# One-core recurrence, router, experts and output network: embedding loaded by element and normalised in the routing, three clamps on VectorE, unread transposes on TensorE

### What is the reference?

```python
# recurrence over 4 x 8 heads, 768 steps, head size 48
f = 1 / (1 + exp(-f_logit))
state = f[..., t, :, None] * state + k_t (outer) v_t;  y_t = q_t @ state
x = y as 3072 tokens x 384
# router, 8 experts, one per token
xn = x / (norm(x) + 1e-6);  en = expert_emb / (norm(expert_emb) + 1e-6)
logits = xn @ en.T / tau;  expert = argmax;  gate = softmax value of it
out[token] = gate * (relu(x @ w1[e]) @ w2[e])          # 384 -> 1024 -> 384
# second network on all tokens
a = x @ w1;  b = x @ w2;  h = (a * b) @ w3;  y = h @ w_out   # 384 -> 1024 -> 384
```

### Which lines change?

The loop over further slots takes them in pairs, so that a count of eight has four trips to skip and not seven, and the table rounds the count up to an even number. The eight embedding norms are no longer worked out at the start: the raw embedding goes into `pick` by eight loads of 384 single elements each, and a second copy by three loads of 1,024 elements, which is squared and summed after the last tile; the logits are multiplied by the inverse norms in the routing. The zero rows are stored after the first four stages of the loop. The first three clamps are made on VectorE, the constants for the routing are made by GpSimd in steps 2 and 3, and tile 0's copy of q is moved ahead of an exponential on ScalarE. TensorE gets 32 transposes of the unit matrix that nobody reads. Slot 0 waits for two fewer of the low parts of w3 @ w_out at its start. Group 0 does two first-half products before the second halves. The last p_lo of each group is made on VectorE. Six scatters, not four, go ahead of the gathers. The diff, cut:

```diff
-SLOTS = E + (NTOK - 1) // SW
+SLOTS = E + 2 * -(-((NTOK - 1) // SW) // 2)
-        sp.wait_ge(pads_done, 3)
-        for i in range(SUB):
-            sp.dma_start(xs_dram[NTOK + i * P:NTOK + (i + 1) * P, :], zero_rows[:]).then_inc(zero_out, 16)
...
+        sp.wait_ge(pick_done, 1)
+        for h in range(H):
+            sp.dma_start(pick[h % 2 * HP:h % 2 * HP + D, h // 2, 2 * D:],
+                         emb[:, h * D:(h + 1) * D].rearrange("e d -> d e"), allow_slow_non_contiguous=True
+                         ).then_inc(emb_in, 16)
...
         four(1)
+        sp.dma_start(tau_sb[:], tau).then_inc(small_in, 16)
+        for k in range(KD):
+            sp.dma_start(en_t[:, k, :], emb[:, k * P:(k + 1) * P].rearrange("e p -> p e"),
+                         allow_slow_non_contiguous=True).then_inc(emb_turned, 16)
+        sp.wait_ge(pads_done, 3)
+        for i in range(SUB):
+            sp.dma_start(xs_dram[NTOK + i * P:NTOK + (i + 1) * P, :], zero_rows[:]).then_inc(zero_out, 16)
...
-        with sp.Fori(E, SLOTS) as t:
-            with sp.If(t < slots):
-                slot(t)
+        with sp.Fori(0, (SLOTS - E) // 2) as m:
+            with sp.If(m * 2 + E < slots):
+                with sp.Fori(0, 2) as u:
+                    slot(m * 2 + E + u)
...
         def before_clamp(i, r):
             pool.wait_ge(f_landed[r % 4], (i - r % 4) * 4 + 16)
-            need(pool, lg_done, i if isinstance(i, int) and i == 2 else i - 1)
+            need(pool, lg_done, i if isinstance(i, int) and i == 3 else i - 1)
...
+        def whole_constants():
+
+            pool.memset(ones[:], 1.0)
+            alone(pool.memset(restart[:], 1.0))
+            alone(pool.memset(restart[:, :, 0:1], 0.0))
+
...
+        def counted_constants():
...
         def step(s, r):
-            if (i := tile_of(s, 3, 2)) is not None:
+            if (i := tile_of(s, 3, 3)) is not None:
                 before_clamp(i, r + 3)
             if (i := tile_of(s, -2)) is not None:
                 decay(i, r + 2)
-            if (i := tile_of(s, 3, 2)) is not None:
+            if (i := tile_of(s, 3, 3)) is not None:
                 clamp(i, r + 3)
             if (i := tile_of(s, 1)) is not None:
                 scale_q(i, r + 1)
+            if isinstance(s, int) and s == 2:
+                whole_constants()
+            if isinstance(s, int) and s == 3:
+                counted_constants()
 
 
...
-        for i in range(4):
+        for i in range(6):
             scatter(i)
         pool.wait_ge(x_stored, 16 * NT)
         pool.wait_ge(ids_done, 1)
         for k in range(SUB):
             gather(k)
-        for i in range(4, NT):
...
-            for f in range(KF):
+            for f in range(KF - 1):
                 low_product(g * KF + f)
...
+        def warm(n):
+
+            for _ in range(n):
+                pe.transpose(b_x[:, 0:P], ident[:], ident[:])
...
+            if isinstance(s, int) and s < 0:
+                warm({-3: 14, -2: 0, -1: 10}[s])
             if (i := tile_of(s, 0)) is not None:
                 scores(i, r)
             if (i := tile_of(s, 2)) is not None:
                 cumulate(i, r + 2)
             if (i := tile_of(s, -1)) is not None:
                 if isinstance(i, int) and i == 0:
-                    pe.wait_ge(en_done, 1)
+                    pe.wait_ge(emb_in, 16 * H)
                 rows_and_logits(i)
             if (i := tile_of(s, 1)) is not None:
                 if isinstance(i, int) and i == 0:
                     pe.wait_ge(pads_done, 1)
+                    warm(8)
                 turn_qk(i, r + 1)
-                if isinstance(i, int) and i == 0:
-                    turn_emb()
             if (i := tile_of(s, 0)) is not None:
                 if isinstance(i, int) and i == 0:
                     pe.wait_ge(blank_done, 1)
...
+        pe.wait_ge(en_sq_done, 1)
+        pe.matmul(b_x[:, P:P + KD * E], ones[:], en_sq[:].rearrange("p k e -> p (k e)"), start=True, stop=True
+                  ).then_inc(en_sums, 1)
         pe.transpose(b_x[0:1, 0:P], least_e[:], ident[:]).then_inc(least_turned, 1)
...
                     need(pe, mT_act if k < 2 else mT_dve, t * 2 if k < 2 else t)
+                    if isinstance(t, int) and k == 0:
+                        pe.wait_ge(w34_lo_done, KF)
...
-        pe.wait_ge(w34_lo_done, KF)
+        pe.wait_ge(w34_lo_done, KF - 2)
         slot(0)
...
         def group(g):
-            for f in range(KF):
+            if isinstance(g, int):
+                pe.wait_ge(m0l_done, slots)
+                pe.wait_ge(wl_done, slots * KF + 1)
+                up(g, 0, 0)
+                pe.wait_ge(wl_done, slots * KF + 2)
+                up(g, 1, 0)
+                pe.wait_ge(xl_done, slots * KD + KD)
+                pe.wait_ge(wl_done, slots * KF + KF)
+                up(g, 0, 1).then_inc(ab_done, 1)
+                up(g, 1, 1).then_inc(ab_done, 1)
+            for f in range(2 if isinstance(g, int) else 0, KF):
                 need(pe, pr_done, g * KF + max(f - 1, 0))
-                if isinstance(g, int):
-                    pe.wait_ge(wl_done, slots * KF + (f + 1))
-                    if f == 0:
-                        pe.wait_ge(m0l_done, slots)
-                elif f == 0:
+                if f == 0:
                     pe.wait_ge(ml_done, g)
-                for acc, half in ((b_a[f % 2], 0), (b_b[f % 2], 1)):
-                    if isinstance(g, int) and f == 0 and half:
-                        pe.wait_ge(xl_done, slots * KD + KD)
-                        pe.wait_ge(wl_done, slots * KF + KF)
-                    for k in range(KD):
-                        w = [slice(f * DM + k * P, f * DM + (k + 1) * P), slice(k * FF + f * P, k * FF + (f + 1) * P)][half]
-                        mm = three(acc[:], w_hi[:, half, w], w_lo[:, half, w], m_hi[:, k, :], m_lo[:, k, :],
-                                   k == 0, k == KD - 1)
-                mm.then_inc(ab_done, 1)
+                up(g, f, 0)
+                up(g, f, 1).then_inc(ab_done, 1)
...
-                        pe.wait_ge(pl_done, g * KF + (f + 1))
+                        if f < KF - 1:
+                            pe.wait_ge(pl_done, g * (KF - 1) + (f + 1))
+                        else:
+                            pe.wait_ge(last_pl_done, g + 1)
...
+            if isinstance(s, int) and s == -1:
+                copy_qT(0, 0)
...
-        act.activation(rt[:, 64:64 + NT], nsq[:], ACT.Sqrt).then_inc(norm_done, 1)
+        act.activation(rt[:, 64:64 + NT + E], nsq[:], ACT.Sqrt).then_inc(norm_done, 1)
...
+            if (i := tile_of(s, 3, 1)) is not None:
                 low_logs(i, r + 3)
+            if isinstance(s, int) and s == -3:
+                first_clamp(2)
...
         dve.memset(b_y[:], 0.0).then_inc(blank_done, 1)
+        first_clamp(0)
+        first_clamp(1)
         dve.memset(yT[:], 0.0).then_inc(blank_done, 1)
         dve.wait_ge(masks_done, 3)
         dve.tensor_copy(upto_r[:], upto[:])
-        first_clamp(0)
-        first_clamp(1)
         dve.tensor_copy(pick[:, :, 0:2 * D].rearrange("p j (g d) -> p j g d", g=2),
                         ident[:].rearrange("p (g d) -> p g d", g=2)[:, :, 0:D].unsqueeze(1).to_broadcast([P, NP, 2, D]))
-        dve.wait_ge(emb_step, 2)
-        link(dve.tensor_scalar_add(emb_n[:, 2:3], emb_n[:, 1:2], EPS_NORM))
-        dve.reciprocal(emb_n[:, 3:4], emb_n[:, 2:3]).then_inc(emb_step, 1)
+        dve.memset(pick[:, :, 2 * D:], 0.0).then_inc(pick_done, 1)
         low_logs(0, 0)
-        dve.wait_ge(emb_step, 3)
-        dve.wait_ge(blank_done, 2)
-        dve.tensor_scalar(emb_pad[:, :, 0:D], emb_sb.rearrange("p (h d) -> p h d", h=H), emb_n[:, 3:4], None, ALU.mult)
-        dve.tensor_scalar(emb_sq, emb_sb, emb_n[:, 3:4], None, ALU.mult).then_inc(emb_step, 1)
-        low_logs(1, 1)
-        dve.wait_ge(small_in, 16)
-        link(dve.reciprocal(rtau[:], tau_sb[:]))
         dve.wait_ge(pads_done, 2)
         steps(dve, step)
 
         dve.wait_ge(const_done, 1)
+        dve.wait_ge(small_in, 16)
+        dve.reciprocal(rtau[:], tau_sb[:])
+        dve.wait_ge(emb_turned, 16 * KD)
+        dve.tensor_tensor(en_sq[:], en_t[:], en_t[:], ALU.mult).then_inc(en_sq_done, 1)
 
         for r in range(RING):
             dve.wait_ge(last_landed[r], 16 * (NT // RING))
         dve.tensor_reduce(least_e[:], e_all[:].rearrange("p i j -> p (i j)"), AXX, ALU.min).then_inc(least_done, 1)
+        dve.wait_ge(en_sums, 1)
         dve.wait_ge(least_turned, 1)
+        dve.tensor_reduce(nsq[:, NT:NT + E], b_x[:, P:P + KD * E].rearrange("p (k e) -> p e k", k=KD), AXX, ALU.add)
...
+        scale_e = rt[:, 128 + NT:128 + NT + E].unsqueeze(1).to_broadcast([P, NT, E])
         link(dve.tensor_scalar(rt[:, 160:160 + NT], rt[:, 128:128 + NT], rtau[:, 0:1], None, ALU.mult))
-        link(dve.tensor_tensor(L, raw_logits[:], by_tile(rt[:, 160:160 + NT]), ALU.mult))
+        link(dve.tensor_tensor(Lx, raw_logits[:], scale_e, ALU.mult))
```

(124 more changed lines are left out.)

### What did one profiled run look like?

One profiled execution on the slowest core, in us unless ns is written; L12 is line 12 of the kernel. 1 busy time (PEld: TensorE's weight loads), 2 busy tenths in 40 slices (PEclk: granted clock), 3 DMA queues, 4 the chain that ended last, 5 costly groups with the idle time before them and its releaser, 6 DMA issues.

```text
span 748.2 us, 13666 instructions
## 1 busy us (share of the span) xinstructions
PE 724.1 (97%) x4832; PEld 645.6 (86%) x4832; DVE 322.1 (43%) x528; ACT 281.4 (38%) x520; POOL 211.7 (28%) x246
## 2 busy tenths in 40 slices
PE   5999999999999999999999989999999999999995
PEld 3999999956699999999999978988988989889885
DVE  6777776647437546556465531211212112112110
ACT  6666666434135535445354332212123022121220
POOL 7656666307720000000000003214133052141341
PEclk9999999999999999999999999999999999999998
DMA  8787885254478435355244340000000010000001
GB/s 253 195 231 218 257 241 145 66 163 137 149 234 228 133 120 168 93 159 165 88 136 148 116 150 0 1 11 32 1 23 20 0 42 0 11 32 0 25 18 42
DMA packets 78542, 79.51 MB, mean 106 GB/s; under 512 B 20688, under 2 KB 66776, under 8 KB 78512
## 3 DMA queue, kind: packets, MB, share of 16 engines
q1 hardware_dynamic: 75184, 68.88, 31.4%
q0 software_dynamic: 3328, 10.25, 3.8%
HBM read 64.09 MB, written 15.02 MB: 106 GB/s over the span
## 4 chain that ended last, share of the span: by engine, by line
PE 71%; issue 16%; POOL 10%; ACT 1%; DVE 0%; DMA 0%; POOLq 0%; DVEq 0%
PE bank L773 9%; PE bank L775 9%; PE bank L774 9%; POOL p_lo L596 7%; PE b_a L773 6%; PE b_a L774 6%; PE b_a L775 6%; PE b_a L633 4%; PE bank L642 3%; PE bank L673 3%; POOL out L601 3%; PE bank L682 3%; PE bank L662 3%; PE bank L743 3%; PE b_a L743 3%
## 5 line engine op out<-in xcount | busy, mean ns | idle before, releaser
L596 POOL TENSOR_TENSOR p_lo<-prod,p_hi 128x512 fp32r<-128x512 f32 x48 | 61.4, 1285 | 430.2 <-ACT p_hi L1017 430.2
L1014 ACT COPY a_sb<-b_a 128x512 f32<-128x512 f32 x48 | 28.2, 587 | 224.4 <-PE bank L775 224.4
L1348 DVE TENSOR_TENSOR prod<-bank,a_sb 128x512 f32<-128x512 f32 x48 | 33.2, 691 | 165.9 <-ACT a_sb L1014 165.9
L978 ACT ACTIVATE h_hi<-b_a 128x432 fp32r<-128x432 f32 x64 | 34.0, 532 | 119.5 <-PE b_a L775 119.5
L1313 DVE SCALAR_TENSOR_TENSOR h_lo<-b_a,h_hi 128x432 fp32r<-128x432 f32 x64 | 38.8, 606 | 90.8 <-ACT h_hi L978 90.8
L773 PE MATMUL bank<-h_hi,w_hi 128*128 128x432 f32 x192 | 70.1, 365 | 0.1
L773 PE MATMUL b_a<-x_hi,w_hi 128*128 128x432 f32 x192 | 68.9, 359 | 1.2 <-DVE w_lo L1244 1.2
L1244 DVE TENSOR_TENSOR w_lo<-w_raw,w_hi 128x768 fp32r<-128x768 f32 x72 | 67.4, 956 | 6.0
L775 PE MATMUL b_a<-x_hi,w_lo 128*128 128x432 f32 x192 | 68.7, 358 | 0.0
L774 PE MATMUL b_a<-x_lo,w_hi 128*128 128x432 f32 x192 | 68.7, 358 | 0.0
L775 PE MATMUL bank<-h_hi,w_lo 128*128 128x432 f32 x192 | 68.7, 358 | 0.0
(11 more groups left out here) (199 smaller groups left out, 1430.9 us busy)
## 6 DMA issues: line engine op xcount, KB each, us to landing
w_raw<-sets SPq DMA_DIRECT2D x80, 192.0 KB, 3.3
w_raw<-sets SPq DMA_DIRECT2D x40, 384.0 KB, 3.8
ring_all<-qkvf SPq DMA_DIRECT2D x24, 384.0 KB, 4.0
xs<-x_sorted SPq DMA_DIRECT2D x9, 772.0 KB, 5.9
ring_f<-qkvf SPq DMA_DIRECT2D x24, 192.0 KB, 4.2
ring_all<-qkvf SPq DMA_DIRECT2D x24, 192.0 KB, 3.5
x_recurrence<-x_all SPq DMA_DIRECT2D x24, 192.0 KB, 3.6
w_sb<-w_t SPq DMA_DIRECT2D x8, 512.0 KB, 5.0
```

What stands on the lines that cost most here:

```text
L596: pool.tensor_tensor(p_lo[:, f, :], prod[:, f % 2, :], p_hi[:, f, :].bitcast(F32), ALU.subtract).then_inc(pl_done, 1)
L978: act.activation(h_hi[:, f % 2, 0:SW], b_h[f % 2][:, 0:SW], ACT.Relu).then_inc(hh_done, 1)
L1014: act.copy(a_sb[:, f % 2, :], b_a[f % 2][:]).then_inc(as_done, 1)
L1348: dve.tensor_tensor(prod[:, f % 2, :], b_b[f % 2][:], a_sb[:, f % 2, :], ALU.mult).then_inc(pr_done, 1)
```

### How fast was the old version?

| what | value |
|---|---|
| median of three runs | 750.49 us |
| the profiled execution | 749.98 us, span 748.2 us |
| TensorE matmuls busy | 724.1 us, 97% of the span |
| VectorE, ScalarE, GpSimd busy | 322.1, 281.4, 211.7 us |
| granted TensorE clock, 40 slices | tenths: 9 in all but the last, which has 8 |
| DMA | 79.51 MB, mean 106 GB/s; first six slices 195 to 257 GB/s |
| expert layer matmuls `b_a<-x_hi,w_hi` | x192, that is 24 in each of eight slots |
| matmul `b_a<-m_hi,w_hi` 128x512 | mean 395 ns |
| GpSimd p_lo, 128x512 | x48, mean 1285 ns |
| VectorE prod, 128x512 | x48, mean 691 ns |
| TensorE's waits for GpSimd's p_lo | 1.5 us in total, 6 times, longest 0.2 us |
| load of `e_all`, 2.0 KB as 512 elements | median 2.5 us to landing |
| store of zero rows, x4, 193.0 KB each | median 6.9 us to landing |

### Faster or slower?

Run time went down by 0.83%.

The changed kernel takes 743.92 us (median of four runs, 743.43 to 744.31) against 750.40 us for the kernel before on the same chip: ratio 0.9917, 95% interval 0.9898 to 0.9935. That is 6.5 us less. 8.6 were predicted, and the time lies inside the range. The times of the kernel before fall in two groups, and three of its four here are in the longer one (750.32 to 751.17 us); against its one shorter time, 748.64 us, the changed kernel gains 4.7 us. The two profiled executions have spans of 748.2 and 742.0 us, 6.2 us apart, and the two traces say where.

A forecast was written before the change was run, and what follows sets the result against it. TensorE, 97% busy, was taken to bound the kernel, so only gaps and slow stretches could be won. 3.5 + 1.1 + 2.5 + 2.0 - 0.5 = 8.6 us gave 741.9; predicted 741.8 us, range 738.8 to 746.0.

The forecast's parts named there:

- The start: Start of the kernel: tile 0's scores near 11.5 us at full pace; gain 3.5 us, estimated between 1 and 5.
- The load of tile 4's f: At the start: a clamp's load, earlier now but behind 3,072 single elements, keeps the second tile from coming at will.
- the strongest way to slower: Element loads serialise, TensorE waits until about 28 us, later three with zero rows starve the ring: about 756 us; slower 0.03.
- Slot 0: At slot 0: TensorE's wait of 1.16 us goes, counted as 1.1 us gain.
- Group 0: Ahead of group 0: fewer skipped trips give 1.0 us, slow matmuls behind the gap 1.5 us more.
- the first term: Ahead of group 0: seven skipped trips make the 2.36 us idle, about 0.34 us each; three fewer give 1.0 us.
- The second term: Behind the gap at group 0: slow matmuls (0.77 and 0.63 us) may go with the shorter gap, 1.5 us.
- The groups: In each group: the wait for two p_lo in a row on GpSimd goes; six gaps with refill give 2.0 us.
- The routing: Before the flag: squares, a small matmul and an added reduction cost 0.5 us; added routing operations hide behind w3 @ w_out.

The follow-up runs named there:

- two other versions with the same order of loads: The changed kernel with the last p_lo of each group back on GpSimd, 747.07 us, and the changed kernel with single loop trips back, 746.72 us.

### Why was the prediction right, and which terms were not?

The change made the kernel 6.5 us faster (743.92 against 750.40 us, ratio 0.9917, interval 0.9898 to 0.9935). The main cause is in the last part of the kernel. Between the profiled executions, the entry of the second network lost an idle time of 2.36 us on TensorE, made by skipped loop trips, and the slow matmuls behind it (3.8 us), and the six groups lost a wait for GpSimd each (0.49 us a group, 3.0 in all). The rebuilt start won 4.6 us and gave back 5.2. About 1.5 of the 6.5 us, the slow matmuls, hang on the clock having fallen there in the kernel before, whose profiled run and three of whose four times lie in the longer of its two groups of times (750.2 to 751.2 us, the other being 747.6 to 748.7). The forecast was faster, by 8.6 us, and held; its terms held as follows.

**The start: 3.5 us, between 1 and 5, was forecast; 4.59 came, and did not stay.** The reasoning, that the embedding's norm, two table loads and half pace go, was right. Tile 0's scores were expected near 11.5 us and stand at 11.74; tile 1's moved from 21.19 to 16.60. Most of it is TensorE's pace. Without the unread transposes, in a version with the later stall removed, tile 1 came at 20.32 us, and the kernel took 741.75 us and not 739.26. So the earlier clamps and the missing embedding work are worth 0.9 us at tile 1. The transposes add 1.7 to 3.7, as tile 1 stood between 16.60 and 18.62 us in the six executions with them: in all six the sixteen matmuls of tile 0 ran at full pace, in two of them the first real matmul did already. The load of tile 4's f was expected to hold the second tile back; GpSimd did wait 2.81 us for it, but TensorE did not. The Trainium skill, page "TensorE: Matmul & The Clock Gate", section "Part 1: The HAM clock gate", says that the throttled state is the default and that activity releases it. The durations agree (2.08 and 1.16 us for tile 0's sixteen matmuls without and with the transposes). The granted clock does not show it: it reads 1.00 in these stretches in either case.

**The step that failed: the moved loads and stores were put into the strongest way to slower, and at nothing into the sum.** The prediction named that "the later three with the zero rows starve the ring" and gave it only a place among the unlikely. It happened in the profiled execution, once, between tiles 7 and 8. All four timed runs have a mean granted clock of 0.993 or 0.994, where the versions without the stall have 0.995 to 0.998, so it probably happened in each. Tau, three loads of 1,024 single elements and four stores of zero rows hold the issuing queue from 41.57 to 48.02 us. The small load of `e_all` behind them is issued at 49.16, and GpSimd, waiting for it, stands 7.07 us. TensorE then idles 3.42 us, and its granted clock is 0.53 for the next 3.5 us. Together that step lasts 10.95 us and not 5.72. Eight issues at the 0.43 us that one issue takes in the trace of before would have been 3.4 us on top of a tile's own; three element loads in a row took 0.49, 1.14 and 1.83 us, and no row of before priced that. With the zero rows moved behind the recurrence the kernel took 739.94 us and had no long step; with the element loads spread over three stages it took 739.55 us and had one of 6.54 us; with both, 739.26 us. Either half removed was enough for the time, though the first of these had tile 1 at 18.48 us, where the stall is shorter in any case; the second had it at 16.94, and its tile 8 came at 57.80 and not 61.87 us. That fits their sum against a limited lead, and neither the bytes alone nor the element loads alone. How long the stall is also varies: two other versions with the same order of loads lost 2.6 and 1.2 us there in their profiled executions. Their tile 1 had come at 18.62 and 18.58 us and not at 16.60, so what the start wins less, the stall takes less.

**Slot 0: 1.1 us was forecast; 1.44 came and 0.96 went again in slot 1.** The wait of 1.16 us for the last low parts of w3 @ w_out is gone. But slot 1 waits 0.89 us for its x_lo, and shortly before that ScalarE waits 1.66 us for a load of slot 1's weights. These loads start when all scatters have landed, and the last scatter is issued at 208.25 us, no earlier than before (207.89). That alone does not make the wait. From the first of these loads to slot 1's turn are 12.4 us (211.11 and 223.52). With the zero rows late and the element loads spread they are 12.3 (207.78 and 220.11), and slot 1 lost nothing. Of seven profiled executions with the new start of slot 0, two show the wait (0.89 and 0.91 us, behind 1.66 and 1.74 us of ScalarE's), five do not. So the 0.96 us belong to a load that came late in some executions; what delayed it was not tested.

**Group 0: 2.5 us was forecast, 3.82 came, and the size of the first term was wrong.** The reading that the idle time is made by skipped trips and not by the w_lo that the profile names was right. With the single trips back and all else as changed, the gap was 2.31 us again. And in the changed kernel TensorE starts the group at 437.35 us, before VectorE starts the w_lo at 438.19. But "about 0.34 us each", three fewer giving 1.0, was wrong: from the last matmul of the slots to the first of the group are 2.71 us with seven trips and 0.42 with four, where 0.20 is the rule. The gap is not proportional to the trips, so what failed is the price of the term. What fits is that the first of them run while TensorE still has matmuls ahead of it, but no run shows how many. The second term, slow matmuls that may go with the gap, was 1.5 us as forecast, in an execution of the kernel before where the clock had fallen. It is not there to win in every execution: behind the gap of 2.31 us the clock stayed at 1.00.

**The groups: 2.0 us was forecast, 3.0 came.** The mechanism held, and the loss was mis-sized: the prediction took about 0.35 us a group, and it is 0.49. The last low part on VectorE takes 1.02 us and not 0.7, which cost nothing, as both are done before TensorE asks. With the last low part back on GpSimd five groups took 2.44 us longer. The wait in brackets, 0.24 us, is half of the loss; the spacing of the matmuls (0.93 and 0.60 us where 0.52 is the rule) shows the rest.

**The routing: 0.5 us was forecast as a loss, 0.40 came.** The added operations on the norms, later in the routing, hid as forecast.

The terms too small (by 1.3 and 1.0 us) and the term too large (3.5 where -0.6 stayed) nearly cancelled; the sum was nearer than its parts, and that was luck.

### What carries over to other kernels?

Work moved out of a tight start into a steady loop is paid there: add up the issue times of everything put in one place on an in-order DMA queue, hold them against the lead of the load behind them that is needed first, and spread them over the stages. Price a wait on TensorE by the spacing of its instructions, and an idle time of 2 to 3 us with the slow stretch that may follow it. Skipped loop trips are work as well, and fewer trips, here by a body skipped in pairs, took nearly all of their cost away.

### What was not expected of the hardware?

- TensorE's granted clock fell to about half behind a single idle time: to 0.53 after 3.42 us in the recurrence and to 0.51 after 2.36 us ahead of group 0. After 2.31 us at the same place it stayed at 1.00, and it also did after 1.64 us and 0.63 us in the recurrence. With the single trips back it fell to 0.57 for 4 us at the start of w3 @ w_out, behind waits of 0.69 and 1.06 us, with which the other executions kept 1.00. The times of the kernel before fall in two groups 2.5 us apart, with mean granted clocks of 0.997 and about 0.994.
- At the start of a kernel the granted clock reads 1.00 while the matmuls run at half pace, 2.08 us against 1.16 for sixteen.
- Three loads of 4 KB each in single elements held the issuing queue 3.54 us when issued in a row, and 0.44 to 0.51 us each when they were spread over three stages. Eight of 1.5 KB each held it 5.89 us at the start.
- Seven skipped trips of a loop with a large body put 2.5 us between TensorE's matmuls beyond the usual spacing, four put 0.2 us.
